# Attention, spectral mixer and spatial gating in one kernel: first loads and calls reordered, batch 0's layer norm in fp32r passes

### Which function is being tuned?

```python
def _attn_ref(q, k, v, S1, S2):              # 4 heads, head_dim 32, r = 8
    a, b = S1 x, S2 x;  phi(x) = outer(a, b) # 64 features
    num = phi(q) (phi(k)^T v);  den = phi(q) sum_s phi(k) + 1e-06
    return num / den
def _moe_ref(x, w_ch1, w_ch2):
    u = x + real(fft2(x))                    # over tokens and channels
    un = (u - mean(u)) / sqrt(var(u) + 1e-06)
    return u + relu(un @ w_ch1) @ w_ch2      # 128 -> 512 -> 128
def _moe2_ref(x, w_in, w_spatial, b_spatial, w_out):
    h = relu(x @ w_in);  u, v = h[..., :512], h[..., 512:]
    v_n = (v - mean(v)) / sqrt(var(v) + 1e-06)
    v_s = einsum('ts,bsd->btd', w_spatial, v_n) + b_spatial
    return (u * v_s) @ w_out
```

### What was edited?

The first loads go out in another order: the first queries before the rest of the keys, batch 1's keys, the Fourier tables and batch 1's queries before the centering matrix, w1 and the other weights. Batch 0's centering and variance, two float32 products before, become two fp32r passes over the high and low part, as the other batches have it; so its centering waits for the split of u, and its squares are rounded and split too, with one buffer for the rounded squares. All five engines get a new order of calls. Of the order, the early part is shown.

```diff
@@ loads (sync engine)
             load_wk()
-            load_k(0)
+            load_k(0, 0)
             load_q_part(0)
+            load_k(0, 1)
             load_expand()
             load_v(0)
             load_q_part(1)
+            load_k(1, 0)
+            load_tables()
+            load_q(1)
             load_center()
-            load_k(1)
-            load_tables()
+            load_ds()
             load_wi()
-            load_q(1)
-            load_ds()
             load_w(0)
...
@@ GpSimd
             raw_rest(0)
             w_rest_of(0, 0)
+            raw_rest(1)
+            u_rest(0, 0)
+            u_rest(0, 1)
+            u_rest(0, 2)
+            sq_rest(0, 0)
+            sq_rest(0, 1)
             w_rest_of(0, 1)
             w_rest_of(0, 2)
             w_rest_of(1, 0)
+            sq_rest(0, 2)
             w_rest_of(1, 1)
             w_rest_of(1, 2)
+            x2_rest(0, 0)
             w_rest_of(2, 0)
...
@@ ScalarE, square
                 last = act.activation(sq[:, c, 0:tn], stat_bank(b, c, 0)[:, 0:tn], ACT.Square)
-                if b:
+                if i:
                     act.wait_ge(var_done, i)
-                    last = act.activation(sq_part[0][:, 0:tn], stat_bank(b, c, 0)[:, 0:tn], ACT.Square)
+                last = act.activation(sq_part[0][:, 0:tn], stat_bank(b, c, 0)[:, 0:tn], ACT.Square)
                 last.then_inc(squared, 1)
@@ ScalarE, order of calls
             ab_round(0, 2)
-            raw_round(0)
+            den_copy(0, 0)
             query(0, 2, 0)
             query(0, 2, 1)
-            den_copy(0, 0)
+            tables_round()
             num_copy(0, 0)
+            den_copy(0, 1)
+            num_copy(0, 1)
+            den_copy(0, 2)
+            num_copy(0, 2)
             ab_round(1, 0)
-            den_copy(0, 1)
-            round_w(0)
-            den_copy(0, 2)
-            num_copy(0, 1)
+            keys(1, 0)
             query(1, 0, 0)
-            num_copy(0, 2)
-            keys(1, 0)
-            keys(1, 1)
-            round_w(1)
+            raw_round(0)
+            raw_round(1)
             dft_copy(0, 0)
+            dft_copy(0, 1)
             query(1, 0, 1)
-            dft_copy(0, 1)
             dft_copy(0, 2)
             w1_round()
-            round_w(2)
+            keys(1, 1)
+            round_w(0)
+            sines_copy(0, 0)
+            round_w(1)
...
@@ TensorE, center_u
-                if b == 0:
-                    if c < 2:
-                        pe.wait_ge(u_done, c + 1)
-                else:
-                    pe.wait_ge(u_split, i + 1)
+                pe.wait_ge(u_split, i + 1)
...
-                if b == 0:
-                    last = mm(out, cen_r[:].bitcast(F32), stream(b)[:, t0:t0 + tn], True, True)
-                else:
-                    mm(out, cen_r[:], u_part[0][:, t0:t0 + tn], True, False)
-                    last = mm(out, cen_r[:], u_part[1][:, t0:t0 + tn], False, True)
-                last.then_inc(centered, 1)
+                mm(out, cen_r[:], u_part[0][:, t0:t0 + tn], True, False)
+                mm(out, cen_r[:], u_part[1][:, t0:t0 + tn], False, True).then_inc(centered, 1)
@@ TensorE, variance
                 pe.wait_ge(squared, i + 1)
-                if b:
-                    pe.wait_ge(sq_split, i - NC + 1)
+                pe.wait_ge(sq_split, i + 1)
...
-                if b == 0:
-                    last = mm(out, avg_r[:].bitcast(F32), sq[:, c, 0:tn], True, True)
-                else:
-                    mm(out, avg_r[:], sq_part[0][:, 0:tn], True, False)
-                    last = mm(out, avg_r[:], sq_part[1][:, c, 0:tn], False, True)
-                last.then_inc(var_done, 1)
+                mm(out, avg_r[:], sq_part[0][:, 0:tn], True, False)
+                mm(out, avg_r[:], sq_part[1][:, c, 0:tn], False, True).then_inc(var_done, 1)
@@ TensorE, order of calls
             numden(0, 2)
+            center_w1()
+            keys(1, 0)
             query(1, 0, 0)
-            keys(1, 0)
             keys(1, 1)
-            center_w1()
-            query(1, 0, 1)
             dft_over_d(0, 0)
             dft_over_d(0, 1)
+            query(1, 0, 1)
...
+            kv(1, 0)
             query(1, 1, 0)
-            kv(1, 0)
             kv(1, 1)
+            query(1, 1, 1)
             center_u(0, 0)
+            numden(1, 0)
+            ab(1, 2)
             center_u(0, 1)
-            query(1, 1, 1)
             center_u(0, 2)
-            numden(1, 0)
+            variance(0, 0)
+            variance(0, 1)
+            query(1, 2, 0)
             up(0, 0, 0)
             up(0, 0, 1)
...
```

More of the change, by code:

```diff
@@ L231, in load_k @@
                 if b == 0:
-                    for t, landed in ((slice(0, 4 * P), ld_k_first), (slice(4 * P, NT * P), ld_k0)):
-                        sp.dma_start(early(0).k_sb[:, t], kT[0][:, t]).then_inc(landed, 16)
+                    t, landed = ((slice(0, 4 * P), ld_k_first), (slice(4 * P, NT * P), ld_k0))[half]
+                    sp.dma_start(early(0).k_sb[:, t], kT[0][:, t]).then_inc(landed, 16)
                 else:
@@ L1041, in _ @@
-            query(3, 0, 1)
-            keys(3, 1)
-            gate_u(1, 1, 1)
             ab_round(3, 1)
-            num_copy(3, 0)
             g_round(1, 1, 0)
             query(3, 1, 0)
+            gate_u(1, 1, 1)
+            den_copy(3, 0)
+            query(3, 1, 1)
             gate_u(1, 1, 2)
+            num_copy(3, 0)
+            out_copy(1, 0)
+            num_copy(3, 1)
+            ab_round(3, 2)
             g_round(1, 1, 1)
-            query(3, 1, 1)
-            den_copy(3, 0)
@@ L2005, in _ @@
             warm(4)
+            keys(0, 0)
             ab(0, 0)
-            keys(0, 0)
             keys(0, 1)
@@ L2114, in _ @@
-            spatial(0, 0, 0, 2, 3)
-            v_half(0, 7)
-            spatial(0, 0, 1, 3, 4)
-            down(1, 0, 3)
+            down(1, 0, 2)
+            spatial(0, 0, 1, 2, 3)
+            spatial(0, 0, 0, 3, 4)
+            spatial(0, 0, 3, 2, 4)
+            v_half(0, 7)
+            down(1, 0, 3)
+            spatial(0, 0, 2, 3, 4)
+            up(1, 1, 0)
+            spatial(0, 0, 0, 4, 5)
+            v_half(0, 8)
             up(1, 1, 1)
-            v_half(0, 8)
+            spatial(0, 0, 2, 4, 5)
@@ L2133, in _ @@
-            gate_u(0, 0, 0)
-            spatial(0, 0, 3, 3, 5)
-            up(1, 2, 1)
-            spatial(0, 0, 3, 5, 6)
-            up(1, 2, 2)
-            spatial(0, 0, 0, 6, 7)
-            spatial(0, 0, 3, 6, 7)
-            spatial(0, 0, 2, 5, 6)
-            spatial(0, 0, 1, 6, 7)
+            up(1, 2, 0)
+            up(1, 2, 1)
+            spatial(0, 0, 0, 5, 6)
+            spatial(0, 0, 1, 6, 7)
+            up(1, 2, 2)
+            spatial(0, 0, 2, 5, 7)
+            spatial(0, 0, 3, 5, 6)
@@ L2161, in _ @@
             project(0, 0, 1)
-            spatial(0, 1, 1, 2, 3)
+            spatial(0, 0, 3, 8, 9)
+            spatial(0, 1, 0, 4, 5)
             keys(2, 0)
+            keys(2, 1)
+            spatial(0, 1, 1, 1, 3)
             ab(2, 0)
-            spatial(0, 1, 0, 2, 4)
+            kv(2, 0)
             project(0, 0, 2)
-            spatial(0, 1, 0, 4, 6)
+            spatial(0, 1, 0, 5, 7)
             query(2, 0, 0)
-            spatial(0, 1, 0, 6, 7)
-            project(0, 0, 3)
-            spatial(0, 1, 0, 7, 8)
@@ L2172, in _ @@
-            keys(2, 1)
-            query(2, 0, 1)
-            gate_u(0, 1, 0)
-            spatial(0, 1, 1, 3, 4)
-            kv(2, 0)
-            gate_u(0, 1, 1)
-            spatial(0, 1, 0, 8, 9)
-            ab(2, 1)
-            kv(2, 1)
-            spatial(0, 1, 1, 4, 6)
-            spatial(0, 1, 2, 0, 2)
-            spatial(0, 1, 1, 6, 7)
+            spatial(0, 1, 1, 3, 6)
+            query(2, 0, 1)
+            spatial(0, 1, 0, 7, 8)
+            gate_u(0, 1, 0)
+            spatial(0, 1, 0, 8, 9)
@@ L2202, in _ @@
-            gate_u(0, 2, 1)
+            spatial(0, 1, 3, 4, 5)
+            spatial(0, 2, 0, 1, 2)
             numden(2, 2)
-            spatial(0, 2, 0, 1, 4)
+            spatial(0, 2, 0, 2, 3)
+            spatial(0, 1, 3, 5, 6)
+            spatial(0, 2, 0, 3, 4)
+            spatial(0, 1, 3, 6, 7)
+            spatial(0, 2, 0, 4, 6)
+            spatial(0, 1, 3, 7, 8)
             project(0, 1, 1)
-            spatial(0, 1, 3, 5, 6)
-            spatial(0, 2, 0, 4, 5)
-            spatial(0, 1, 3, 6, 7)
@@ L2218, in _ @@
-            spatial(0, 2, 0, 8, 9)
-            spatial(0, 2, 1, 0, 1)
             dft_over_s(2, 0, 0)
@@ L2231, in _ @@
             center_u(2, 0)
-            spatial(0, 2, 2, 3, 5)
+            project(0, 2, 0)
             v_half(1, 0)
             v_half(1, 1)
-            spatial(0, 2, 3, 0, 1)
-            project(0, 2, 0)
+            spatial(0, 2, 2, 3, 5)
             center_u(2, 1)
             variance(2, 0)
-            spatial(0, 2, 2, 5, 7)
+            spatial(0, 2, 2, 5, 6)
             v_half(1, 2)
```

(239 more changed lines are left out.)

988 lines of the change are left out of this document (451 added, 537 removed).

### Where does the old version spend its time?

The page is one execution under the profiler, slowest core; times in us unless marked ns, Lnnn a source line. Parts: engine busy times, 40 slices in busy tenths (PEclk is TensorE's granted clock), DMA queues, the critical chain, the costliest instruction groups (busy, mean ns, idle before and its releaser), DMA issues.

```text
span 455.5 us, 6697 instructions
## 1 busy us (share of the span) xinstructions
PE 436.9 (96%) x2519; PEld 407.9 (90%) x2519; DVE 217.4 (48%) x483; ACT 207.6 (46%) x457; POOL 156.5 (34%) x160
## 2 busy tenths in 40 slices
PE   7959978799999999999999999999999999999997
PEld 5648857699999999999999899999999999999996
DVE  3563688979533444666524364474621027411100
ACT  3645796765432633754441452665422235423121
POOL 3226653563330022652260110563312414533220
PEclk9979999999999999999999999999999999999999
DMA  8943151010010003000010000000000000000000
GB/s 277 274 169 92 58 168 33 1 49 3 8 45 1 0 1 118 17 1 17 1 52 19 0 1 17 2 0 17 0 1 17 2 17 0 1 16 19 0 17 16
DMA packets 7772, 17.65 MB, mean 39 GB/s; under 512 B 736, under 2 KB 3936, under 8 KB 7650
## 3 DMA queue, kind: packets, MB, share of 16 engines
q1 hardware_dynamic: 7740, 17.23, 11.9%
HBM read 15.00 MB, written 2.23 MB: 38 GB/s over the span
## 4 chain that ended last, share of the span: by engine, by line
PE 90%; ACT 3%; DMA 2%; issue 2%; POOL 1%; DVE 1%; SPq 1%; DVEq 0%; ACTq 0%
PE spatial L1698 52%; PE hidden L1698 20%; PE front L1698 18%; DMA stream<-qT 1%; DMA stage<-wT 1%; POOL w_lo L370 1%; POOL u_lo L379 0%; POOL v_lo L421 0%; ACT w_hi L578 0%; ACT w_ta L582 0%; ACT stream L633 0%; ACT w_tb L581 0%; ACT stream L634 0%; ACT early_next L625 0%; SPq L233 0%
## 5 line engine op out<-in xcount | busy, mean ns | idle before, releaser
L1698 PE MATMUL spatial<-w_hi,v_hi 128*128 128x352 f32 (+1 forms) x384 | 128.9, 336 | 0.1
L1698 PE MATMUL spatial<-w_lo,v_hi 128*128 128x352 f32 (+1 forms) x384 | 125.7, 327 | 0.0
L1698 PE MATMUL spatial<-w_hi,v_lo 128*128 128x352 f32 (+1 forms) x384 | 125.6, 327 | 0.0
L400 POOL TENSOR_TENSOR g_lo<-late,g_hi 128x352 fp32r<-128x352 f32 (+1 forms) x47 | 45.7, 977 | 170.4 <-ACT g_hi L751 170.4
L1399 DVE TENSOR_TENSOR late<-spatial,late 128x352 f32<-128x352 f32 (+1 forms) x48 | 25.6, 534 | 105.3 <-PE spatial L1698 67.4
L1698 PEld LDWEIGHTS spatial<-w_hi,v_hi 128*128 128x128 f32 x384 | 72.1, 188 | 2.5 <-DVE late L1399 0.5
L1698 PEld LDWEIGHTS spatial<-w_lo,v_hi 128*128 128x128 f32 x384 | 72.1, 188 | 1.8
L1698 PEld LDWEIGHTS spatial<-w_hi,v_lo 128*128 128x128 f32 x384 | 72.1, 188 | 0.0
L421 POOL TENSOR_TENSOR v_lo<-vn,v_hi 128x512 fp32r<-128x512 f32 x32 | 41.6, 1304 | 58.5 <-ACT v_hi L739 58.5
L751 ACT ACTIVATE g_hi<-late 128x352 fp32r<-128x352 f32 (+1 forms) x47 | 23.3, 504 | 41.6 <-DVE late L1399 41.6
L760 ACT ACTIVATE late<-hidden 128x352 f32<-128x352 f32 (+1 forms) x40 | 18.6, 465 | 35.0 <-PE hidden L1698 30.7
(11 more groups left out here) (222 smaller groups left out, 865.3 us busy)
## 6 DMA issues: line engine op xcount, KB each, us to landing
stage<-wT SPq DMA_DIRECT2D x8, 544.0 KB, 3.7
v_sb<-vN SPq DMA_DIRECT2D x4, 576.0 KB, 5.8
stream<-qT SPq DMA_DIRECT2D x3, 544.0 KB, 3.7
out<-o_sb SPq DMA_DIRECT2D x8, 176.0 KB, 1.8
ds_sb<-dft_s SPq DMA_DIRECT2D x1, 1164.5 KB
early<-kT SPq DMA_DIRECT2D x2, 576.0 KB, 3.7
out<-o_sb SPq DMA_DIRECT2D x4, 192.0 KB, 2.1
early_next<-kT SPq DMA_DIRECT2D x1, 576.0 KB, 7.2
```

Of the source, the lines that this page charges most:

```text
L400: pool.tensor_tensor(g_part[1][:, i % 2, 0:tn], gT[:, i % 2, 0:tn], g_part[0][:, i % 2, 0:tn].bitcast(F32), ALU.subtract).then_inc(g_split, 1)
L1698: return nc.tensor.matmul(out, lhsT, rhs, start=start, stop=stop)
```

### How long did it take before?

| | before |
|---|---|
| time, median of 3 runs | 456.67 us (456.37 to 458.96) |
| profiled execution: own time / span | 457.29 / 455.5 us |
| TensorE matmul busy | 436.9 us (96%) |
| VectorE / ScalarE / GpSimd busy | 217.4 / 207.6 / 156.5 us |
| TensorE busy 0 to 22.8 us | 18.97 us |
| TensorE busy 22.8 to 34 us, granted clock | 5.53 of 11.2 us, 0.73 |
| TensorE busy 34 to 57 us | 22.85 of 23 us |
| TensorE busy 57 to 91 us | 27.86 of 34 us |
| TensorE busy 91 to 342 us | 250.99 of 251 us |
| TensorE busy 342 to 455 us | 110.69 of 113 us |

### What was expected?

TensorE was taken to bound the kernel, busy 436.9 of 455.5 us. The sum was written as 456.7 - 5.7 - 3 - 1.6 + 3 + 1 = 447.4, stated as 448.0 us, range 441.5 to 455.5.

### Did it help?

Change in run time: +0.53%.

| | before | changed |
|---|---|---|
| time, median of 20 runs each | 456.94 us (453.98 to 458.96) | 459.06 us (457.73 to 462.32) |
| changed / before | | 1.0053, 95% interval 1.0031 to 1.0075 |
| profiled execution: own time / span | 457.29 / 455.5 us | 457.73 / 455.9 us |
| TensorE matmul busy | 436.9 us | 437.7 us |
| VectorE / ScalarE / GpSimd busy | 217.4 / 207.6 / 156.5 us | 222.7 / 208.1 / 161.1 us |

The change made the kernel a little slower, by about 2.4 us going by the ratio. The two profiled executions are only 0.44 us apart, so their traces show why no gain came, and not the whole of this loss. The stretches of the changed kernel, to be set beside the table of before; the columns are the stretch, its length, the busy time (and instructions) of TensorE's matmuls, its weight loads, VectorE, ScalarE and GpSimd, then the granted clock, the DMA share and GB/s.

A forecast was written before the change was run, and what follows sets the result against it.

The forecast's parts named there:

- The hole of 5.67 us closes: TensorE's wait from 23.29 us, before batch 1's key projection, should close with numerator copies ahead of weight roundings: about -5.7 us.
- Some of what is won returns as waits, +1: VectorE and ScalarE, already busy most of 57 to 91 us, return some early gain as waits there: +1 us.
- Behind the hole the clock costs 3 us, which is saved: Behind the early hole TensorE ran at a lower granted clock, as in 18 key matmuls; without the hole, -3 us.
- Two fp32r passes, -1.6, and a chain of squares, +3: Batch 0's centering and variance: six cheaper calls, -1.6 us; square, split and variance chain before the first up-projection, +3 us.
- The rival named in the prediction: GpSimd splits spatial weights only after batch 0's squares; spatial products wait for tiles, variance chain uncovered: about 462 us, chance 0.07.

### Why was the prediction wrong?

448 us was predicted, 459.06 us came, 0.5% above the kernel before; the forecast of a gain failed. The sum itself was added up wrongly: 456.7 - 5.7 - 3 - 1.6 + 3 + 1 gives 450.4 and not 447.4, as if the +3 had been left out. That slip is 3 us of the 11 us between forecast and measurement; the rest is in the terms.

- **The main cause** is the weight stream. With the new lists six of the eight big spatial weight tiles are loaded 14 to 22 us later (the third at 49.16 instead of 29.83 us, the last at 75.8 instead of 61.5 us), and GpSimd's last split of them starts at 87.6 instead of 78.5 us. They then meet the passage from batch 0's v (the half of the last layer's hidden values that the spatial product mixes) to batch 1's u (the Fourier layer's sum), where the call at the head of TensorE's list needs v. With all work for tiles 2 to 7 taken out, the changed kernel took 452.14 us (0.9925 of the kernel before, instead of 1.0053: 5.8 us less), the kernel before only 0.5 us less (0.9988), which its interval does not tell from nothing. The 5.3 us between the two effects are clear of the noise: I estimate plus or minus 2.7 us from the intervals.
- The late stream shows in three places; what each is worth alone was not measured. ScalarE stood 3.2 us at tile 6's load with batch 0's second and third v tile behind it, and TensorE 5.21 us in all; without the work for the tiles that wait was 0.78 us. ScalarE's roundings and GpSimd's splits stood ahead of v, and TensorE waited 1.89 us at the first spatial product, 0.91 us without them. And GpSimd's splits slowed VectorE's residual additions of batch 1, 6.75 us for 3.18 us, and 3.16 us again without the splits. Taking only the loads away hardly helped (457.04 us, 1.004 of before): a wait of 2.40 us for VectorE came up in place of the load's.
- **"The hole of 5.67 us closes"** was right. In the changed kernel TensorE is busy 10.17 instead of 5.53 us between 22.8 and 34 us, and batch 1's second Fourier product starts 9.6 us earlier, at 65.67 us.
- **"Some of what is won returns as waits, +1"** is the step that failed. It was sized from VectorE's and ScalarE's busy shares; it should have been sized by following what the moved calls wait for. From that Fourier product to batch 1's third variance, at 98 us, the changed kernel takes 32.31 us and the kernel before 22.16 us: about 10 us came back instead of 1. TensorE's waits there add up to 7.6 us (5.21, 1.89 and two of 0.27 us), for 2.4 us before; the low clock costs an estimated 4.1 us, and 0.5 us is an up-projection that the kernel before had done earlier. Without the work for tiles 2 to 7 the same stretch took 25.69 us.
- **"Behind the hole the clock costs 3 us, which is saved"** had the price right and the saving wrong. The low spell moved instead of going away. By busy time times the missing share of the clock, in stretches of 2 us, I estimate 2.9 us before (28 to 36 us), 4.1 us in the changed kernel (78 to 92 us), 3.4 us with the old hole alone closed (24 to 32 us) and 3.2 us in the changed kernel without the work for tiles 2 to 7 (48 to 54 and 82 to 88 us). Closing the old hole alone gave 456.22 us, 0.998 of before (0.9945 to 1.0014), not the 8.7 us of these two terms; its profiled execution was 3.5 us shorter, but executions of the kernel before spread over 5 us.
- The small net loss goes with the clock as well. The mean granted clock over a span was 0.988 in the 20 runs of the changed kernel and 0.9935 in the 31 runs of the kernel before that were timed with the experiments; the difference of 0.0055 is 2.5 us of 456 us, an estimate as large as the loss of 2.4 us. No experiment took the low clock away by itself.
- **"Two fp32r passes, -1.6, and a chain of squares, +3"**: the passes take 0.33 us each for two records of 0.46 us, and the chain shows as one wait of 1.61 us. Put back to float32, the changed kernel took 458.04 us (1.0048 against 1.0053 of before). The two terms cancel within the noise, where the prediction had them at +1.4.
- The rival named in the prediction saw that GpSimd would split the tiles late, but put the cost at the spatial products' wait for tiles, at 462 us and a chance of 0.07. Its time came closer than the forecast; its mechanism was half right. TensorE's waits for v, and not for tiles, are where the late stream showed.

The residual additions read two SBUF operands, and took up to 1.25 us each beside GpSimd's splits, for 0.44 us alone. VectorE's rows at 86 us of the changed kernel show the difference beside one subtraction of GpSimd (86.16 to 87.60 us): an addition with one operand in PSUM (the tile `hidden`) and then one with both in SBUF, which takes 0.53 us alone.

```profile
86.16 1.44 POOL L422 TENSOR_TENSOR v_lo<-vn,v_hi 128x512 fp32r<-128x512 f32 x1
...
86.40 0.51 DVE L1373 TENSOR_TENSOR early<-hidden,early 128x352 f32<-128x352 f32 x1
86.95 1.04 DVE L1375 TENSOR_TENSOR stream<-stream,early 128x352 f32<-128x352 f32 x1
```

The Trainium skill, "GPSIMD Engine Reference", section "8. Key points", says that GpSimd shares its interfaces to SBUF with VectorE and contends with VectorE instructions that have two SBUF inputs. The traces agree: the addition with two SBUF operands was slowed (1.04 us for 0.53), the one with an operand in PSUM was not (0.51 us).

Left open: without the work for tiles 2 to 7 the changed kernel is 3.8 us ahead of the kernel before without it, not the 8 us by which its Fourier product starts earlier (67.92 for 75.87 us). Of the 3.6 us that its passage is still longer (25.69 for 22.13 us) the low clock at 82 to 88 us is an estimated 1.6 and the up-projection 0.5; the rest was not followed. The 1.6 us waits at a query and at a variance and the low clock at 48 to 54 us were seen in it too, but not taken away one by one.

### What carries over to other kernels?

Where every engine works through a fixed list, a call that waits for a transfer holds up all behind it; moving it later moves the hole, with the transfers that it releases. Before counting an early gain, follow the moved work to where it lands, and look at which engine is idle there, which transfers it frees, and whether TensorE has other ready work. In this kernel the low clock came back behind other waits when the first was closed, so its time is not to be counted as saved with one wait.

### What did the runs show of the hardware?

VectorE's additions of two SBUF operands and GpSimd's SBUF subtractions get in each other's way: a pair of additions took 2.29 us beside GpSimd's splits and 0.79 us right after them, and the splits of the weights rose from a median of 941 to 999 ns with the longest at 1262 ns. VectorE's busy time rose by 5.3 us with the same number of instructions; 3.6 us of it are the eight residual additions of batch 1.

The granted clock falls to half (1.2 of 2.4 GHz) also behind short waits. In the kernel before with its old hole cut down to 1.25 us, TensorE was busy 2.35 us between 20 and 24 us, and the clock then stood at 0.50 from 26 to 30 us while TensorE was busy throughout. The same waits do not always bring it: behind waits of 1.58 and 1.61 us before 49 us the changed kernel kept the clock at 1.00 up to 76 us, and with the work for tiles 2 to 7 taken out the same two waits were followed by a clock of 0.50 at 50 to 52 us.

What the spell costs shows in whole runs too, as far as nothing else parts them. Of the 31 runs of the kernel before that were timed with the experiments, five had a mean clock of 1.00 and took 453.62 to 454.49 us; the nine at 0.988 and 0.989 took 456.22 to 458.35 us, on average 3.4 us more.
